# First phase of a fused attention and expert kernel: raw fp32 weight products, a two-step lag of the down products, and batch 1's first half placed ahead of the loop

**Trace summary.** How to read it: one execution, slowest core, us unless ns; L and a number is a source line. 1 busy time by engine, 2 the same in 40 slices (tenths; PEclk the granted TensorE clock), 3 DMA queues, 4 the chain that set the end, 5 groups by cost and what they waited for, 6 DMA issues and landing times.

```text
span 1173.5 us, 14667 instructions
## 1 busy us (share of the span) xinstructions
PE 1130.1 (96%) x5789; PEld 969.9 (83%) x5789; DVE 717.3 (61%) x1233; ACT 427.5 (36%) x807; POOL 12.0 (1%) x15
## 2 busy tenths in 40 slices
PE   7777898999999999999999999999999999999998
PEld 5565677888888888888888888888888898888887
DVE  6656564555554455455445555567878776787666
ACT  3232233323333233233233233344545453545343
POOL 2100000000000000000000000000000000000000
PEclk9798999999999999999999999999999999999999
DMA  8223020110110100100101101101000000000011
GB/s 324 81 81 117 1 72 1 37 36 1 37 36 2 54 18 19 36 20 19 36 19 36 37 1 37 36 1 36 19 19 18 29 26 19 18 0 1 36 72 54
DMA packets 11905, 45.25 MB, mean 39 GB/s; under 512 B 1344, under 2 KB 1344, under 8 KB 10432
## 3 DMA queue, kind: packets, MB, share of 16 engines
q1 hardware_dynamic: 11840, 44.34, 10.8%
HBM read 39.62 MB, written 4.72 MB: 38 GB/s over the span
## 4 chain that ended last, share of the span: by engine, by line
PE 90%; DVE 7%; ACT 2%; issue 1%; DVEq 0%
PE bank L576 11%; PE bank L578 11%; PE bank L577 11%; PE bank L566 6%; PE bank L568 6%; PE bank L567 6%; PE bank L675 6%; PE bank L668 6%; PE bank L667 6%; PE bank L666 6%; PE bank L677 6%; PE bank L676 6%; PE bank L496 1%; PE bank L497 1%; PE bank L498 1%; PE bank L452 1%
## 5 line engine op out<-in xcount | busy, mean ns | idle before, releaser
L576 PE MATMUL bank<-down_hi,part_hi 128*128 128x512 f32 x576 | 229.4, 398 | 9.7 <-DVE acc L1105 9.5
L578 PE MATMUL bank<-down_hi,part_lo 128*128 128x512 f32 x576 | 227.7, 395 | 0.0
L577 PE MATMUL bank<-down_lo,part_hi 128*128 128x512 f32 x576 | 227.6, 395 | 0.0
L823 ACT ACTIVATE part_hi<-bank 128x384 fp32r<-128x384 f32 x192 | 94.3, 491 | 329.8 <-PE bank L568 329.7
L1095 DVE SCALAR_TENSOR_TENSOR part_lo<-bank,part_hi 128x384 fp32r<-128x384 f32 x192 | 106.9, 557 | 126.6 <-ACT part_hi L823 126.6
L566 PE MATMUL bank<-a_hi,wp_hi 128*128 128x384 f32 (+1 forms) x512 | 158.3, 309 | 5.3 <-issue 2.4
L568 PE MATMUL bank<-a_hi,wp_lo 128*128 128x384 f32 (+1 forms) x512 | 157.2, 307 | 0.0
L567 PE MATMUL bank<-a_lo,wp_hi 128*128 128x384 f32 (+1 forms) x512 | 157.0, 307 | 0.0
L1025 DVE TENSOR_TENSOR wp_lo<-bank,wp_hi 64x512 fp32r<-64x512 f32 x128 | 88.2, 689 | 109.2 <-ACT wp_hi L773 107.1
L576 PEld LDWEIGHTS bank<-down_hi,part_hi 128*128 128x128 f32 x576 | 109.8, 191 | 34.6 <-issue 11.6
L578 PEld LDWEIGHTS bank<-down_hi,part_lo 128*128 128x128 f32 x576 | 109.8, 191 | 23.5
(11 more groups left out here) (102 smaller groups left out, 1471.7 us busy)
## 6 DMA issues: line engine op xcount, KB each, us to landing
stage<-weights SPq DMA_DIRECT2D x46, 512.0 KB, 3.3
qT<-q_t SPq DMA_DIRECT2D x4, 1152.0 KB, 7.4
vS<-v_s SPq DMA_DIRECT2D x4, 1024.0 KB, 6.1
kT<-k_t SPq DMA_DIRECT2D x3, 1152.0 KB, 5.2
out<-acc SPq DMA_DIRECT2D x3, 1024.0 KB, 4.3
out<-acc SPq DMA_DIRECT2D x6, 256.0 KB, 2.2
kT<-k_t SPq DMA_DIRECT2D x2, 576.0 KB, 4.4
early_row<-weights SPq DMA_DIRECT2D x2, 512.0 KB, 9.8
```

Of the source, the lines that this page charges most:

```text
L576: nc.tensor.matmul(to, s_hi, w_hi, start=(f == 0), stop=False)
L577: nc.tensor.matmul(to, s_hi, w_lo, start=False, stop=False)
L578: mm = nc.tensor.matmul(to, s_lo, w_hi, start=False, stop=(f == SLICES - 1))
```

**Old kernel.**

- time before, median of 3 (lowest to highest): 1177.8 us (1174.54 to 1178.32)
- the profiled execution: 1175.25 us, span 1173.5 us
- PE busy in the span: 1130.1 us (96%)
- DVE / ACT / POOL busy: 717.3 (61%) / 427.5 (36%) / 12.0 us (1%)
- PE share of the chain that ended last: 90% (DVE 7%, ACT 2%)
- PE busy in the first seven of 40 slices (29 us each), tenths: 7777898
- granted PE clock in the same slices, tenths: 9798999

**Reference program.**

```python
p_packed = sm_attn(p, k, v)          # batch 4, 8 heads, 576 tokens, 32 packed, head_dim 64
x = sm_attn(q, p_packed, p_packed)   # turned into (2304, 512)
pr = domain_probs / (domain_probs.sum(-1, keepdims=True) + 1e-09)
out = 0
for e in range(4):                   # w1: 512 x 1024, w2: 1024 x 512
    out += pr[:, e:e+1] * (np.maximum(x @ w1[e], 0.0) @ w2[e])
h = out @ w_in                       # 512 x 2048
y = (h - np.tanh(h)) @ w_out         # 2048 x 512
```

**Patch.**

- The weight products of group 0's first use no longer take split operands. Each is one fp32 matmul with the 64 packed columns of one batch's head pair (`pp_t`) as weights and the raw, unsplit weight row as data, with the pair's 64 rows of the output; before, it was three fp32r matmuls, 128 columns wide. Two pairs share a bank, so the product of a batch is split by two ScalarE and two VectorE instructions over 128 rows, where it was four each over 64 rows. All four raw rows lie in a buffer of their own and are loaded ahead of q or just behind it; the up rows of group 0 are not split any more, and the low part of its down rows is formed by VectorE, which GpSimd did before.
- `first_down` runs two steps behind its `up`, where it ran one behind.
- For batch 1 the scores, maxima, exponentials and the turning of the first attention stand ahead of the loop, inside batch 0's chain; the loop begins with its stage 3. Batch 0's third unit of the second attention moves into steps 0 and 1. A batch takes 10 half steps in place of 11, with its instructions shared out anew, and batch 3 begins at half step 20 in place of 21.

```diff
-FIRST_STAGE = {1: -1, 2: 10, 3: 21}
-STAGES_OF_BATCH = 11
+
+FIRST_STAGE = {1: -2, 2: 10, 3: 20}
+STAGES_OF_BATCH = 10
+WRITTEN_OUT = 3
+DOWN_LAG = 2
+FIRST_PRODUCTS = BATCH * PAIRS // 2
...
-    return [(b, half_step - f) for b, f in FIRST_STAGE.items() if 0 <= half_step - f < STAGES_OF_BATCH]
+    return [(b, half_step - f) for b, f in FIRST_STAGE.items()
+            if (WRITTEN_OUT if b == 1 else 0) <= half_step - f < STAGES_OF_BATCH]
...
-        early_rows = [sb(f"early_row{STAGES + i}", "x", zone[3] + 2 * a2b + i * 2 * GROUP_F * 4, [P, 2, GROUP_F])
-                      for i in range(2)]
+        raw_rows = sb("raw_rows", "w0", 0, [P, SLICES, 2, GROUP_F])
...
-        WP_BANK = [(6, 7, 0, 6), (3, 5, 3, 5)]
+        WP_BANK = [(6, 7), (3, 5)]
...
             load_k(0)
             load_v(0)
+            sp.dma_start(prob_raw[:], probs).then_inc(prob_loaded, 16)
+            for row in range(2):
+                sp.dma_start(raw_rows[:, row], weights[0, row]).then_inc(raw_loaded[row], 16)
             load_q(0)
-            sp.dma_start(prob_raw[:], probs).then_inc(prob_loaded, 16)
+            for row in range(2, SLICES):
+                sp.dma_start(raw_rows[:, row], weights[0, row]).then_inc(raw_loaded[row], 16)
+            load_k(1)
+            load_v(1)
+            load_q(1)
             sp.wait_ge(p_ready, 2)
-            load_row(0, 0, 0)
-            load_row(0, 1, 1)
-            for i in range(2):
-                sp.dma_start(early_rows[i][:], weights[0, STAGES + i]).then_inc(early_loaded[i], 16)
-            for b in range(1, BATCH):
+            for slot in range(STAGES):
+                load_row(1, slot, slot)
+            for b in range(2, BATCH):
                 load_k(b)
                 load_v(b)
                 load_q(b)
-            sp.wait_ge(row_split, SLICES)
-            for slot in range(STAGES):
-                load_row(1, slot, slot)
...
-            staged = stage + early_rows
-            for row in range(SLICES):
-                pool.wait_ge(up_high0, row + 1)
-                nc.gpsimd.tensor_tensor(out=up_lo[0][:, row, :], in0=staged[row][:, 0, :],
-                                        in1=up_hi[0][:, row, :].bitcast(F32), op=ALU.subtract).then_inc(up_low0, 1)
-            for row in range(SLICES):
-                pool.wait_ge(row_hi, row + 1)
-                nc.gpsimd.tensor_tensor(out=down_lo[0][:, row, :], in0=staged[row][:, 1, :],
-                                        in1=down_hi[0][:, row, :].bitcast(F32), op=ALU.subtract).then_inc(row_split, 1)
...
-            def first_product(b, pair):
-                if pair == 0:
-                    pe.wait_ge(ppt_split, b + 1)
-                if b == 0:
-                    pe.wait_ge(up_low0, pair + 1)
-                    if pair == 2:
-                        pe.wait_ge(s2_turned, 1)
-                    if pair == 3:
-                        pe.wait_ge(wp_split, 1)
-                elif pair >= 2:
-                    pe.wait_ge(wp_split, PAIRS * b + pair - 1)
-                weight_product(b // 2, pair, bank[:, WP_BANK[min(b, 1)][pair], :])
+            def first_product(b):
+                for pair in range(PAIRS):
+                    if b == 0:
+                        pe.wait_ge(raw_loaded[pair], 16)
+                    mm = nc.tensor.matmul(bank[rows_of(b, pair), WP_BANK[min(b, 1)][pair // 2], :],
+                                          pp_t[b % 2][:, pair, :], raw_rows[:, pair, 0, :], start=True, stop=True)
+                    if pair % 2 == 1:
+                        mm.then_inc(w_formed, 1)
 
             def attention_stage(b, i):
                 if i in (0, 1):
@@ -521,11 +512,10 @@
                     turn_packed(b)
                 if i == 5:
                     scores2(b, 0)
-                if i in (6, 8):
-                    scores2(b, i // 2 - 2)
                 if i in (6, 7):
-                    for pair in range(2):
-                        first_product(b, 2 * (i - 6) + pair)
+                    scores2(b, i - 5)
+                if i == 6:
+                    first_product(b)
...
             scores2(0, 2)
-            first_product(0, 0)
-            first_product(0, 1)
-            first_product(0, 2)
+            first_product(0)
             scores1(1, 0)
-            keep_busy(4)
-            first_product(0, 3)
             pe.wait_ge(a2T_ready, 1)
             keep_busy(6)
+            scores1(1, 1)
             pe.wait_ge(a2T_ready, 2)
             keep_busy(4)
+            turn_a1(1)
...
-                if step >= 1:
-                    first_down(step - 1)
+                if step >= DOWN_LAG:
+                    first_down(step - DOWN_LAG)
                 for b, i in stages_at(2 * step + 1):
                     attention_stage(b, i)
...
-            def first_high(b, pair):
-                act.wait_ge(w_formed, PAIRS * b + pair + 1)
-                product_high(b, pair, WP_BANK[min(b, 1)][pair])
+            def first_high(b):
+                for g in range(KEY_TILES):
+                    act.wait_ge(w_formed, KEY_TILES * b + g + 1)
+                    nc.scalar.activation(wp_hi[b][:, g, :], bank[:, WP_BANK[min(b, 1)][g], :],
+                                         ACT.Copy).then_inc(wp_high_done, 1)
...
-                if i == 5:
+                if i == 6:
+                    first_high(b)
+                if i in (7, 8, 9):
+                    a2_high(b, i - 7)
+                if i in (5, 6, 7):
+                    exp2(b, i - 5)
+                if i == 9:
                     packed_high(b)
-                    exp2(b, 0)
-                if i == 6:
-                    exp2(b, 1)
-                if i in (6, 7):
-                    for pair in range(2):
-                        first_high(b, 2 * (i - 6) + pair)
-                if i in (7, 8, 10):
-                    a2_high(b, {7: 0, 8: 1, 10: 2}[i])
-                if i == 8:
-                    exp2(b, 2)
...
+                act.wait_ge(raw_loaded[row], 16)
+                nc.scalar.activation(down_hi[0][:, row, :], raw_rows[:, row, 1, :], ACT.Copy).then_inc(row_hi, 1)
 
...
-            up_high_first(0)
-            up_high_first(1)
-            packed_high(0)
-            up_high_first(2)
+            for row in range(3):
+                down_high_first(row)
             exp2(0, 0)
-            up_high_first(3)
+            down_high_first(3)
             exp2(0, 1)
-            first_high(0, 0)
-            first_high(0, 1)
-            first_high(0, 2)
+            first_high(0)
             a2_high(0, 0)
-            first_high(0, 3)
+            exp1(1, 0)
             a2_high(0, 1)
-            exp1(1, 0)
-            exp2(0, 2)
-            for row in range(SLICES):
-                down_high_first(row)
+            exp1(1, 1)
+            copy_a1T(1)
 
             for step in range(GROUP_STEPS):
                 relu_high(step, step % SLICES, FIRST_H_BANK + step % 2)
                 if step == 0:
+                    exp2(0, 2)
+                if step == 1:
                     a2_high(0, 2)
+                    packed_high(0)
                 for half_step in (2 * step, 2 * step + 1):
                     for b, i in stages_at(half_step):
                         attention_stage(b, i)
...
-            def first_low(b, pair):
-                dve.wait_ge(wp_high_done, PAIRS * b + pair + 1)
-                product_low(b, pair, WP_BANK[min(b, 1)][pair])
+            def first_low(b):
+                for g in range(KEY_TILES):
+                    dve.wait_ge(wp_high_done, KEY_TILES * b + g + 1)
+                    nc.vector.tensor_tensor(wp_lo[b][:, g, :], bank[:, WP_BANK[min(b, 1)][g], :],
+                                            wp_hi[b][:, g, :].bitcast(F32), ALU.subtract).then_inc(wp_split, 1)
...
-                if i == 5:
+                if i in (5, 6, 7):
+                    shift2(b, i - 5)
+                if i in (7, 8, 9):
+                    a2_low(b, i - 7)
+                if i == 8:
+                    first_low(b)
+                if i in (6, 7, 8):
+                    normalise2(b, i - 6)
+                if i == 9:
                     packed_low(b)
-                    shift2(b, 0)
-                if i in (7, 8, 10):
-                    a2_low(b, {7: 0, 8: 1, 10: 2}[i])
-                if i in (6, 7, 9):
-                    normalise2(b, {6: 0, 7: 1, 9: 2}[i])
-                if i == 6:
-                    shift2(b, 1)
-                if i in (6, 7):
-                    for pair in range(2):
-                        first_low(b, 2 * (i - 6) + pair)
-                if i == 8:
-                    shift2(b, 2)
+
+            def down_low_first(row):
+                dve.wait_ge(row_hi, row + 1)
+                nc.vector.tensor_tensor(down_lo[0][:, row, :], raw_rows[:, row, 1, :],
+                                        down_hi[0][:, row, :].bitcast(F32), ALU.subtract).then_inc(row_split, 1)
...
+            dve.wait_ge(prob_loaded, 16)
```

(124 more changed lines are left out.)

**Forecast.** TensorE was taken to bound the kernel behind the first phase (96% busy); the change cuts its idling on VectorE and ScalarE in the first 206 us. 6 + 7 + 3 + 2 - 1 + 3 = 20 us gained: 1158 us, range 1147 to 1170.

**Effect.** Change in run time: -2.5%.

The changed kernel takes 1146.5 us (median, 1144.9 to 1147.4) against 1176.2 us before, measured beside it: ratio 0.9752, 95% interval 0.9716 to 0.9788, 29.7 us less. Its profiled span is 1143.8 us against 1173.5 us.

A forecast was written before the change was run, and what follows sets the result against it.

The forecast's parts named there:

- Batch 1's exponential no longer waited for: First phase: TensorE's wait on batch 1's exponential goes, as its maxima come ahead of batch 0's third unit; 6 us gained.
- Product waits: First phase: products no longer wait on a bank between pairs; some returns as up or down waits on VectorE; 7 of 11 us gained.
- TensorE's own work: Weight products of three batches in the loop: four fp32 matmuls take about 1.9 us instead of 2.8 us; 2 us gained.
- The lag: Sums that empty the down banks: VectorE may be a step later, which hides part of them; 3 of 9.5 us gained.
- The start: VectorE takes over four subtractions for the down rows, three microseconds, of which 1 us is charged to the start as loss.
- The clock: First phase: less idling of TensorE should give back some clock; 3 us gained, an estimate.
- The rival: First phase: VectorE's list truly limits each batch, TensorE's waits return elsewhere in full; about 1180 us; chance of slower 0.04.

**Why the prediction's way was right and its size too small.**

The direction was right, the gain was 29.7 us where 20 us were forecast, and 1146.5 us lies half a microsecond below the range's lower end of 1147. The whole gain lies in the first phase. There TensorE's idle time fell by 16.6 us (40.0 to 23.5 us), about the 15 us that the forecast's terms for the waits and the start add up to, and its busy time fell by 13.1 us, where the forecast had 5 us (2 us of work and 3 us of clock). So what was too small is the forecast for TensorE's busy time, above all the term for its clock: 3 us against some 9.7 us.

The largest part of the change are the raw fp32 weight products with what they let fall away (splitting the up rows and the packed keys ahead of the product, GpSimd's subtractions): alone they make the kernel 20 us faster (ratio 0.9834, 0.981 to 0.9857), and with everything but them it takes 1158.0 us, 11.4 us more than the changed kernel and 18 us less than before. The steps one by one:

- **Batch 1's exponential no longer waited for, 6 us.** The wait on it fell from 6.1 to 1.3 us, but the pause (time in which TensorE starts nothing) did not go: before, TensorE stood idle for 5.8 us until 41.4 us, waiting for the exponential; after, it stands idle for 4.7 us until 41.3 us, waiting for VectorE's copy of batch 1's packed keys, three stages further on. So batch 1 is further when the pause comes, and that is likely what was won. With this part alone taken back the wait of 5.6 us on the exponential stood there again and the kernel took 4.2 us more.
- **Product waits, 7 of 11 us.** Near in size: 11.0 us of waits of the products on the low parts went and 5.3 us stand elsewhere (0.9 us before). But the mechanism given, that pairs no longer wait on a bank, does not carry the gain: with a bank for each pair again, four subtractions a batch and 4.8 us of those waits, the kernel took 1147.3 us, within a microsecond of the changed one. What the runs leave is a chain round three engines. In the kernel with split operands and the rest of the change TensorE waited 4.3 us for a low part, ran at 1.2 GHz behind it, ScalarE's list was held by the slow products, and VectorE then stood idle 2.9 us for ScalarE. That shorter work on each of the three loosens it is argued from this trace, not isolated by a run.
- **TensorE's own work, 2 us.** The duration was right: four raw products take 1.9 us, as scaled from the fp32 scores, for 2.8 us before. The forecast took the 2.8 us at full clock. In the kernel with split operands and the rest of the change half of the products of two batches ran at 1.2 GHz behind their waits, at 0.43 us a matmul, and the products of four batches took 14.4 us in place of 7.2 us: this is nearly all of the 7.4 us that TensorE is busy longer there. How much of it is time saved is not shown: with two of the four products issued twice the kernel took 1147.1 us, 0.6 us more, inside the noise of some 3 us, and its profiled execution was 3.3 us longer than that of the changed kernel.
- **The lag, 3 of 9.5 us of waits on the sums.** Mis-sized: they fell to 1.6 us. The lag alone makes the kernel 10 us faster (ratio 0.9915, 0.9881 to 0.9949), all of it in the last eight steps, where 6 us of pauses and a clock of 0.91 vanish, 38.3 us becoming 30.3 us. On top of the other two parts it is worth 1.5 us (1148.0 us without it), within the noise. So no single number belongs to the lag.
- **The start, a loss of 1 us.** Right for TensorE: its first `up` starts at 30.9 us where it started at 30.2 us, 0.7 us later, behind packed keys of batch 0 that come 2 us later (their scores start at 18.2 us, before at 16.3 us). The first ReLU nevertheless starts at 32.3 us in place of 35.3 us: before, that `up` ran at 1.2 GHz, and ScalarE had four high parts of down rows to write ahead of the ReLU (33.3 to 35.4 us). GpSimd's subtractions are gone too. While they ran, two VectorE instructions with two SBUF tiles as inputs took 1.41 and 1.31 us that otherwise take 0.56 us, and a scaling of 12 columns 1.28 us for 0.17 us; only the first of the three, at 20.5 us, lies ahead of the first `up`:
```profile
33.97 1.28 DVE L1004 TENSOR_SCALAR r<-s 128x12 f32<-128x12 f32 x1
35.55 1.31 DVE L1008 TENSOR_TENSOR a<-a,r 128x384 f32<-128x384 f32 x1
```
  The Trainium skill, GPSIMD Engine Reference, section Key points, says that GpSimd shares its SBUF interfaces with VectorE, with contention for VectorE instructions with two SBUF inputs or in a 2-port mode. The trace agrees for the instructions with two inputs (1.41 and 1.31 against 0.56 us); in which mode the scaling ran it does not show.
- **The clock, 3 us.** This is the term that was too small by most: a mean granted clock of 0.91 over 206 us became 0.95 over 176.3 us, 9.7 us of full speed. Of seven stretches at 1.2 GHz in the first phase, each behind one or more pauses, three are left. The drop is not one to one with the pauses: a pause of 2.4 us at 130 us after has no such stretch behind it, and in the kernel with a bank for each pair TensorE is idle 25.0 us over the phase at a clock of 0.98, in the changed one 23.5 us at 0.95. Nor does this gain need the raw products: with everything but them the clock is 0.95 already, over 189.0 us. The Trainium skill, TensorE: Matmul & The Clock Gate, section What's actually happening, puts it so: "the default state is throttled, and activity releases the throttle". The trace agrees: in the last eight steps the clock is 0.91 before, with 6 us of pauses, and 1.00 with the lag alone, without pauses.

The rival, that VectorE's list is the true limit and TensorE's waits come back in full, had a true core: some came back (5.3 us on the low parts, 4.8 us on the packed keys). But 10 half steps in place of 11 are not where anything is won or lost: with 11 again the kernel took 1144.4 us.

What stays open is how the raw products' 11 us divide by cause. By the traces 5.3 us are less idle time of TensorE and 7.4 us shorter products on it (of 12.7 us between the two profiled executions), and some 3 us of the whole stand at the start. The shared banks, TensorE's work, the split of the packed keys and the 10 half steps were each taken back alone, and cost between -2 and +1 us, all within the noise. That they hide one another is the likely reading, as the parts of the change do: the raw products alone gain 20 us, the other two parts together 18 us, and all of them 29.7 us. No run here took several members of the raw products back together short of all, or brought GpSimd's subtractions back alone.

**To carry to other kernels.**

In a phase where three in-order engines wait for one another, do not add up the waits of one engine's list: changes that loosen the same pauses cover for each other (the lag gains 10 us alone and 1.5 us on top; two complementary parts of the change gain 20 and 18 us, the whole 29.7 us), and a wait that is taken away at one instruction can stand at a later one with nearly the same length (5.8 us became 4.7 us). Price a pause of TensorE together with the stretch at half clock that may follow it, and the work that would run in that stretch at half speed.

**What the hardware showed that was not expected.**

- The four fp32 matmuls of a batch, with 64 columns of weights each, are eight instructions of 592 ns in the trace. They start in pairs, the two of a pair within 0.05 us and a pair every 0.43 us, and took 1.88 to 1.92 us together, 0.47 us for a product of 512 columns, where three fp32r matmuls of 128 columns at a pace of 0.23 us took 0.70 us. That the two of a pair write the two halves of a bank is likely from the order of the program; the trace does not name the rows.
- The clock was granted differently to kernels with almost the same list: 0.98 over the first 176.3 us with a bank for each pair, 0.95 in the changed kernel, at 1147.3 and 1146.5 us; and two executions of the kernel with a bank for each pair, with mean clocks of 0.991 and 0.997 over the whole span, both took 1147.3 us. A difference of a few microseconds in one profile's clock is no sign of a better kernel.
